# Reordering the prologue of a delta-rule attention and mixture-of-experts kernel

## The chip, the cores and the metric

The kernel runs on one core of a Trainium2 chip. The metric is the device time in microseconds (us) of one execution, and a comparison uses the median of several runs. Five engines work side by side, each with its own instruction stream: TensorE (PE, matrix products), VectorE (DVE), ScalarE (ACT), GpSimd (POOL) and SyncE (SP, which here only issues DMAs). They meet in semaphores: an instruction adds to one, and an engine waits until one has reached a value. An engine carries out its instructions in the order in which they are written.

## The reference

Three stages follow each other. The first is a delta-rule attention over 768 tokens for 4 x 8 heads of 48 features; per head and token:

```
k_n = k / (|k| + 1e-6)
y[t] = q[t] @ state
state = state + beta[t] * outer(k_n[t], v[t] - state.T @ k_n[t])
```

The second (`_moe_ref`) sends all 3072 tokens of 384 features through 4 experts, relu(x @ w1[e]) @ w2[e], and adds them with normalised probabilities as weights. The third (`_moe2_ref`) chooses one of 8 experts for each token by a normalised score and applies that one alone, times a gate.

## The kernel before

The sequence is cut into 6 chunks of 128 tokens, which stand in the code as 32 units (2 half-chunks of 64 tokens x 16 pairs of heads). For a chunk the kernel does this:

- It loads squared-norm input (`sq`), keys (`kT`, `kN`), queries (`QP`) and values (`vN`). ACT squares, DVE sums (`sums`), ACT takes a root (`norm_root`), and DVE turns it into the scalings `brn` and `gamma` (`norms`).
- PE forms the Gram products of the keys (`gram`), which DVE scales into `L` (`system`). `diagonal` transposes the 32 x 32 diagonal blocks of all units into `Lblk`, `start_inverse` and `invert` invert them in 62 dependent steps (on DVE for chunk 0, on POOL for the others), and `back` transposes the inverse into `TT` and `Dn`.
- PE then builds the off-diagonal part of the inverse in two rounds. `first_products` goes through ACT's copies into `z1`, `second_products` through ACT's copies into `TT`; ACT's `move_early` copies a block inside `TT` beside them. POOL's `values` scales `vN`.
- A scan over the two half-chunks follows: `solved` (PE), `deltas` (ACT), `changes` (PE), `state` (DVE), `outputs` (PE), `x_high`/`x_low` (ACT, DVE), and `recalled`/`residual` (PE, DVE) between the half-chunks. DVE's `masked` scales the `scores` that the outputs use.

For chunk 0 all this is a prologue that runs alone, in the order written by hand at the end of each engine's function and with wide forms of the scan's steps (`wide_...`). For the other chunks it is spread over the slots of the main loop, which has 6 x 32 = 192 steps. A step n is the first product `up(n)` of one weight block with 512 tokens, and `down(n - 1)`, the second product of the block before. Each weight block is loaded by SP into `raw` (3 buffers), split by ACT into a high part (`w_high`) and by POOL or DVE into a low part (`low`, `w_low`). `EARLY = 4` blocks are split in the prologue; `load_raw(3)` waits until block 0's low part is done.

What sets the order around the change:

- ACT's prologue (end of `scalar`): `squares(0)`, `norm_root(0)`, `raw_products`, `squares(1)`, four times `w_high`, `move_early(0, 0)`, `first_products(0)`, `move_early(0, 1)`, `norm_root(1)`, `second_products(0)`, then `wide_deltas` and `wide_x_high` of both half-chunks, then its half of `move_x(0)`.
- DVE's prologue (end of `vector`): after `back(0)` come `sums(1)`, half of `masked`, `norms(1)` (which waits for ACT's `norm_root(1)`), the other half of `masked`, `wide_first_state`, half of `system(1)`, `wide_residual`, `wide_x_low(0)`, the rest of `system(1)`, `wide_x_low(1)`, `wide_state`, `diagonal(1)`, `probabilities`.
- POOL: `values(0)`, `low(0)` to `low(3)`, then the inverse of chunk 1.
- SP issues all loads on one DMA queue in the order written; ACT has a queue of its own, used before only for its half of `move_x`.
- PE's `keep_clock` multiplies constants into a bank that nobody reads: 30 products of 128 columns before the first Gram products, 55 before `first_products(0)`, 60 after the scan.

`up(0)`, the first main-loop product, waits for `x_mv`, the copies of `move_x(0)`, which in turn wait for the last `wide_x_low`.

Of the kernel before, what the change touches and what calls it, by code (L numbers as in the profile page):

```python
# [13 lines left out]
P = 128  # L14
# [14 lines left out]
def program(nc, keep, k_d, q_d, kn_d, ks_d, vn_d, beta_d, probs_d, w_soft, w_top, emb, tau, out, p_d, xs, table):  # L29
# [264 lines left out]
    def sync(sp):  # L294
# [13 lines left out]
        def load_k(c):  # L308
            if c >= 2:
                sp.wait_ge(ch_mm, UN * (c - 1))  # L310
            if c:
                sp.dma_start(kT[:, c % 2, :, :, :].rearrange("p a c n -> p (a c n)"), k_d[c]).then_inc(k_in[c % 2], 16)
            else:
                half = NPAIR * NCH * HALF // 2
                for a0, arrived in ((0, k_first), (8, k_in[0])):
                    sp.dma_start(kT[:, 0, a0:a0 + 8, :, :].rearrange("p a c n -> p (a c n)"),
                                 k_d[0, :, a0 // 8 * half:a0 // 8 * half + half]).then_inc(arrived, 16)

        def load_v(c):
            if c:  # L320
# [29 lines left out]
            sp.dma_start(xs[t * P + j * ROWS:t * P + j * ROWS + P, :], rows).then_inc(xs_out[j % 2], 16)  # L350

        load_squares(0)
        load_k(0)
        sp.dma_start(beta[:, :, :], beta_d).then_inc(b_in, 16)
        sp.dma_start(en[:, :], emb).then_inc(e_in, 16)
        sp.dma_start(taub[:, 0:1], tau.partition_broadcast(P)).then_inc(e_in, 16)
# [22 lines left out]
        for n in range(NSTEP):  # L379
            t, s = divmod(n, SPT)  # L380
            a = att_slot(t, s)
            if RB + 2 <= n + RB < NSTEP:
                load_raw(n + RB)
            if s % NF == NF - 2 and 2 <= (n // NF) + 1 < NT * E1:
                load_p(n // NF + 1)
            if t == 0:
                if s == 0:
                    load_v(1)
                if s in (2, 4):
                    load_q(sp, 1, (s - 2) // 2)  # L390
                if s == 6:
                    load_kn(1)
                if s in (7, 8):
                    for j in range(2 * (s - 7), 2 * (s - 7) + 2):
                        sp.dma_start(xs[(NT - 1) * P + j * ROWS:NT * P + j * ROWS, :], zrow[:, :]).then_inc(
                            xs_zero, 16)
            if t + 2 < NC:
                late = 8 if t == 0 else 0
                if s == 1 + late:
                    load_squares(t + 2)  # L400
                if s == 4 + late:
                    load_k(t + 2)
                if s == 7 + late:
                    load_kn(t + 2)
                if a == 16:
                    load_v(t + 2)
                if a in (19, 21):
                    load_q(sp, t + 2, (a - 19) // 2)
            if a == 19 and t + 1 < NC:
                move_x(t + 1)  # L410
            if t >= 1 and ROUTE + 3 <= s < ROUTE + 3 + SUB:
                store_rows(t - 1, s - ROUTE - 3)
            if t == NT - 1 and s == 2:
                sp.wait_ge(s_ok, UN * NC)
                sp.wait_ge(xl_ok, UN * NC)
                sp.wait_ge(inv_step, INV_STEPS * NC)
                for f in range(NF):
                    sp.dma_start(rawT[:, f, :], w_top[0, f]).then_inc(rawT_in[f], 16)
            if t == NT - 1 and 20 <= s < 20 + HEAD:
                if s == 20:  # L420
                    sp.wait_ge(scattered[0], 16 * SUB * (NT // 2))
                    sp.wait_ge(scattered[1], 16 * SUB * (NT // 2 - 1))
                head_slots(sp, s - 20)
# [8 lines left out]
    def gpsimd(pool):  # L432
# [62 lines left out]
        for n in range(NSTEP):  # L495
            t, s = divmod(n, SPT)
            a = att_slot(t, s)
            if EARLY <= n + 2 < NSTEP and not low_by_vector(n + 2):
                low(n + 2)
            if t >= 1 and s == ROUTE + 10:  # L500
                if t == 1:
                    pool.wait_ge(fill_out, 16)
                scatter(t - 1)
            if a == INV_SLOT and t + 2 < NC:
                values(t + 2)
                start_inverse(pool, nc.gpsimd, t + 2)
                invert(pool, nc.gpsimd, t + 2)
            if t == NT - 1 and s == 26:
                for rows_out in xs_out:
                    pool.wait_ge(rows_out, 16 * (NS - SUB) // 2)  # L510
                pool.wait_ge(xs_zero, 16 * (1 + SUB))
                gather(pool, 0)
# [9 lines left out]


    def scalar(act):
        def squares(c):
            if c == 0:
                act.wait_ge(sq_first, 16)
                nc.scalar.activation(sq[:, 0:NPAIR, :], sq[:, 0:NPAIR, :], ACT.Square).then_inc(sq_half, 1)
            act.wait_ge(sq_in, 16 * (c + 1))
            part = sq[:, 0 if c else NPAIR:NU, :]  # L530
            nc.scalar.activation(part, part, ACT.Square).then_inc(sq_ok, 1)
# [108 lines left out]
        def exponent(t):  # L640
            act.wait_ge(r_lgm, t + 1)
            nc.scalar.activation(ex[:, :, :], ex[:, :, :], ACT.Exp).then_inc(r_exp, 1)

        squares(0)
        norm_root(0)
        raw_products()
        squares(1)
        for n in range(EARLY):
            w_high(n)
        move_early(0, 0)  # L650
        first_products(0)
        move_early(0, 1)
        norm_root(1)
        second_products(0)
        for ch in range(NCH):
            for i in range(2):
                wide_deltas(ch, i)
# [80 lines left out]
    def vector(dve):  # L738
# [11 lines left out]
        def norms(c):  # L750
            dve.wait_ge(root_ok, c + 1)
            nc.vector.reciprocal(rroot[:, :], root[:, :]).then_inc(rroot_ok, 1)
            dve.wait_ge(rroot_ok, 2 * c + 1)
            nc.vector.tensor_tensor(rroot[:, :], ssq[:, :], rroot[:, :], ALU.mult).then_inc(rroot_ok, 1)
            dve.wait_ge(rroot_ok, 2 * c + 2)
            nc.vector.tensor_tensor(norm[:, :], root[:, :], rroot[:, :], ALU.add).then_inc(norm_ok, 1)
            dve.wait_ge(norm_ok, 2 * c + 1)
            nc.vector.tensor_scalar(norm[:, :], norm[:, :], 0.5, 1e-6, ALU.mult, ALU.add).then_inc(norm_ok, 1)
            dve.wait_ge(norm_ok, 2 * c + 2)
            nc.vector.reciprocal(rn[:, :], norm[:, :]).then_inc(rn_ok, 1)  # L760
            dve.wait_ge(rn_ok, c + 1)
            if c >= 2:
                dve.wait_ge(v_ok, c - 1)
            nc.vector.tensor_tensor(brn[:, c % 2, :], beta[:, c, :], rn[:, :], ALU.mult).then_inc(brn_ok, 1)
            dve.wait_ge(brn_ok, c + 1)
            nc.vector.tensor_tensor(gamma[:, c % 2, :], brn[:, c % 2, :], rn[:, :], ALU.mult).then_inc(gamma_ok, 1)
# [252 lines left out]
            nc.vector.memset(b[:, :], 0.0).then_inc(ps_zero, 1)  # L1019
        start_inverse(dve, nc.vector, 0)  # L1020
        sums(0)
        dve.wait_ge(b_in, 16)
        norms(0)
        for v in FIRST_ORDER:
            system(0, v)
        diagonal(0)
        invert(dve, nc.vector, 0)
        back(0)
        sums(1)
        for v in range(2):  # L1030
            masked(0, v)
        norms(1)
        for v in range(2, VN):
            masked(0, v)
        for i in range(2):
            wide_first_state(i)
        for v in range(2):
            system(1, v)
        for i in range(2):
            wide_residual(i)  # L1040
        for i in range(2):
            wide_x_low(0, i)
        for v in range(2, VN):
            system(1, v)
        for i in range(2):
            wide_x_low(1, i)
        for i in range(2):
            wide_state(i)
        diagonal(1)
# [65 lines left out]
    def tensor(pe):  # L1115
# [72 lines left out]
        def wide_solved(ch, i):  # L1188
            if ch == 0:
                pe.wait_ge(copied, 2)  # L1190
                pe.wait_ge(yy_ok, NCH)
                pe.wait_ge(v_ok, 1)
                pe.wait_ge(gr_ok, VN)
            else:
                pe.wait_ge(r_ok, NB * (i + 1))
                pe.wait_ge(u_ok, 2 * i + 2)
            for a in range(8):
                for rows, far in zip(ROWS_T, ROWS_FAR):
                    u = NPAIR * ch + 8 * i + a
                    rhs = wide_R[rows, 8 * i + a, :] if ch else vN[rows, u, :]  # L1200
                    last = nc.tensor.matmul(wide_u[i][far, a, :], TT[rows, u, :], rhs, start=True, stop=True)
            last.then_inc(u_mm, 2)
# [165 lines left out]

        def keep_clock(b, count):
            for _ in range(count):  # L1370
                nc.tensor.matmul(b[:, 0:P], ones[:, :], ones[:, :], start=True, stop=True)

        pe.wait_ge(r_iota, 1)
        keep_clock(bank[4], 30)
        pe.wait_ge(ps_zero, PS_ZEROS)
        for v in FIRST_ORDER:
            gram(0, v)
# [3 lines left out]
            scores(0, ch)  # L1381
        pe.wait_ge(gr_ok, VN)
        pe.wait_ge(inv_step, INV_STEPS - 14)
        keep_clock(bank[3], 55)
        first_products(0)
        second_products(0)
        for i in range(2):
            wide_solved(0, i)
        for i in range(2):
# [2 lines left out]
            wide_outputs(0, i)  # L1392
        for i in range(2):
            wide_recalled(i)
        for i in range(2):
            wide_solved(1, i)
        for i in range(2):
# [1 line left out]
        for i in range(2):  # L1399
            wide_changes(1, i)  # L1400
        pe.wait_ge(xl_ok, UN)
        keep_clock(bank[1], 60)
        pe.wait_ge(s_ok, UN)
        for n in range(NSTEP):
            t, s = divmod(n, SPT)
# [403 lines left out]
```

## Time and profile before

| what | us |
|---|---|
| median of 3 runs (1306.84 to 1308.6) | 1308.48 |
| the profiled execution | 1297.95 |
| its span, first to last instruction | 1296.2 |
| PE busy | 1253.3 (97% of the span) |
| DVE, ACT, POOL busy | 708.7, 514.0, 577.9 |

The profiled execution's own time is 1.75 us above its span and 10.53 us below the median of the runs. A timeline row gives the start, the time from the first start to the last end of the merged instructions, engine, line, operation, output<-input, shape and count; in brackets stands the idle time before them and what ended it. Lines are those of the kernel before.

### The profile page before, as it was taken

To read this page: it belongs to the slowest core of one execution; us is meant where nothing else is said; L and a number is where in the kernel's file an instruction comes from. 1 tells how busy PE (TensorE), PEld (TensorE's weight loads), DVE (VectorE), ACT (ScalarE), POOL (GpSimd) and SP (SyncE) were. 2 spreads that over 40 slices of the span, in tenths; PEclk is the share of its full clock that TensorE was granted. 3 is DMA by queue.
4 is the path that set the end of the run, shared out by engine and by line. 5 is a ranking of instruction groups with operands and counts; after the bars stand their busy time and mean duration, and the time that the engine had idled before them with its cause. 6 is when DMAs were issued, how large, how long until landed. Compare 5 with 4: busy or idle time off the path is not lost.

```text
span 1296.2 us, 29540 instructions
## 1 busy us (share of the span) xinstructions
PE 1253.3 (97%) x12132; PEld 1051.2 (81%) x12132; DVE 708.7 (55%) x1150; ACT 514.0 (40%) x876; POOL 577.9 (45%) x623
## 2 busy tenths in 40 slices
PE   5699999999999999999999999999999999999997
PEld 4688888887788878888787888888888888888886
DVE  8756655557565475655655556422364465625442
ACT  3333442353423543235432344333443344635442
POOL 2366324944359343593426834343454133323322
PEclk7699999999999999999999999999999999999999
DMA  7055225444254333543334333335344215534410
GB/s 250 27 164 186 97 83 146 163 130 82 96 135 162 117 83 96 139 156 117 83 99 127 106 95 76 96 112 199 114 106 141 100 38 198 179 129 134 143 34 31
DMA packets 69313, 154.40 MB, mean 119 GB/s; under 512 B 12305, under 2 KB 28600, under 8 KB 67784
## 3 DMA queue, kind: packets, MB, share of 16 engines
q1 hardware_dynamic: 63976, 141.04, 36.5%
q0 software_dynamic: 4352, 10.45, 2.4%
q8 instruction: 90, 1.47, 0.5%
q10 hardware_dynamic: 864, 1.18, 0.5%
q14 instruction: 31, 0.25, 0.1%
HBM read 139.59 MB, written 11.28 MB: 116 GB/s over the span
## 4 chain that ended last, share of the span: by engine, by line
PE 93%; DVE 3%; issue 1%; DMA 1%; ACT 0%; POOL 0%; SPq 0%; POOLq 0%; DVEq 0%; ACTq 0%
PE bank L1334 11%; PE bank L1335 10%; PE bank L1336 10%; PE bank L1321 10%; PE bank L1323 10%; PE bank L1322 10%; PE bank L1655 8%; PE bank L1670 3%; PE bank L1671 3%; PE bank L1677 3%; PE bank L1289 2%; PE bank L1663 2%; PE bank L1248 2%; PE bank L1139 1%; PE bank L1272 1%
## 5 line engine op out<-in xcount | busy, mean ns | idle before, releaser
L476 POOL TENSOR_TENSOR wsl<-raw,wsh 128x768 fp32r<-128x768 f32 x133 | 245.3, 1845 | 413.9 <-ACT wsh L606 413.8
L880 DVE SCALAR_TENSOR_TENSOR hl<-bank,hh 128x512 fp32r<-128x512 f32 x192 | 132.5, 690 | 391.5 <-ACT hh L610 390.8
L610 ACT ACTIVATE hh<-bank 128x512 fp32r<-128x512 f32 x192 | 114.8, 598 | 551.5 <-PE bank L1323 551.5
L1334 PE MATMUL bank<-hh,wsh 128*128 128x512 f32 x576 | 235.3, 409 | 0.9 <-DVE tmp L910 0.9
L1335 PE MATMUL bank<-hh,wsl 128*128 128x512 f32 x576 | 225.2, 391 | 1.1 <-issue 1.1
L1336 PE MATMUL bank<-hl,wsh 128*128 128x512 f32 x576 | 225.2, 391 | 0.0
L1321 PE MATMUL bank<-xhl,wsh 128*128 128x512 f32 x576 | 224.3, 389 | 0.9 <-DMA xhl<-xhl 0.9
L1322 PE MATMUL bank<-xhl,wsh 128*128 128x512 f32 x576 | 224.1, 389 | 0.0
L1323 PE MATMUL bank<-xhl,wsl 128*128 128x512 f32 x576 | 224.1, 389 | 0.0
L606 ACT ACTIVATE wsh<-raw 128x768 fp32r<-128x768 f32 x192 | 160.7, 838 | 14.2 <-DMA raw<-in_w_soft 14.1
L1334 PEld LDWEIGHTS bank<-hh,wsh 128*128 128x128 f32 x576 | 108.1, 188 | 26.3 <-issue 1.3
L1336 PEld LDWEIGHTS bank<-hl,wsh 128*128 128x128 f32 x576 | 108.1, 188 | 23.8
L1321 PEld LDWEIGHTS bank<-xhl,wsh 128*128 128x128 f32 x576 | 108.1, 188 | 23.7 <-issue 1.1
L1323 PEld LDWEIGHTS bank<-xhl,wsl 128*128 128x128 f32 x576 | 108.1, 188 | 22.6
L1322 PEld LDWEIGHTS bank<-xhl,wsh 128*128 128x128 f32 x576 | 108.1, 188 | 22.6
L1335 PEld LDWEIGHTS bank<-hh,wsl 128*128 128x128 f32 x576 | 108.3, 188 | 20.9 <-issue 1.4
L266 POOL TENSOR_TENSOR outer<-Lblk,Tblk 128x31 f32<-128x31 f32 (+15 forms) x155 | 93.2, 601 | 50.3 <-DVE Lblk L787 38.6
L269 POOL TENSOR_TENSOR Tblk<-Tblk,outer 128x31 f32<-128x31 f32 (+15 forms) x155 | 105.9, 683 | 12.1
L1598 DVE TENSOR_TENSOR hl<-bank,hh 128x512 fp32r<-128x512 f32 x54 | 37.4, 692 | 94.7 <-ACT hh L1547 94.7
L1670 PE MATMUL bank<-wh,hh 128*128 128x384 f32 x216 | 77.4, 359 | 0.0
L1671 PE MATMUL bank<-wl,hh 128*128 128x384 f32 x216 | 73.1, 338 | 0.0
L1507 POOL CAST idx_g<-tab 128x1 int32 (+1 forms) x29 | 5.9, 203 | 141.4 <-PE bank L1649 129.7
(206 smaller groups left out, 1973.3 us busy)
## 6 DMA issues: line engine op xcount, KB each, us to landing
raw<-in_w_soft SPq DMA_DIRECT2D x192, 384.0 KB, 3.1
rawT<-in_w_top SPq DMA_DIRECT2D x64, 384.0 KB, 6.0
QP<-in_q SPq DMA_DIRECT2D x12, 512.0 KB, 6.7
pb<-p_scratch SPq DMA_DIRECT2D x24, 256.0 KB, 3.6
kT<-in_k SPq DMA_DIRECT2D x5, 1024.0 KB, 5.2
vN<-in_vn SPq DMA_DIRECT2D x6, 768.0 KB, 5.0
kN<-in_kn SPq DMA_DIRECT2D x6, 768.0 KB, 5.2
sq<-in_ks SPq DMA_DIRECT2D x5, 768.0 KB, 5.3
```

Source lines behind the costliest of these rows:

```text
L476: nc.gpsimd.tensor_tensor(wsl[:, n % WB, :], raw[:, n % RB, :], f32(wsh[:, n % WB, :]), ALU.subtract).then_inc(wlp_ok, 1)
L606: nc.scalar.activation(wsh[:, n % WB, :], raw[:, n % RB, :], ACT.Copy).then_inc(wh_ok, 1)
L610: nc.scalar.activation(hh[:, n % 2, :], ps_h[n % 2][:, :], ACT.Relu).then_inc(hi_ok, 1)
L880: nc.vector.scalar_tensor_tensor(out=hl[:, n % 2, :], in0=ps_h[n % 2][:, :], scalar=0.0, in1=f32(hh[:, n % 2, :]), op0=ALU.max, op1=ALU.su ...
L1321: nc.tensor.matmul(o, wsh[:, w, cols], x_hi, start=(kk == 0), stop=False)
L1322: nc.tensor.matmul(o, wsh[:, w, cols], x_lo, start=False, stop=False)
L1323: last = nc.tensor.matmul(o, wsl[:, w, cols], x_hi, start=False, stop=(kk == KM - 1))
L1334: nc.tensor.matmul(o, wsh[:, w, cols], hh[:, n % 2, :], start=(f == 0), stop=False)
L1335: nc.tensor.matmul(o, wsl[:, w, cols], hh[:, n % 2, :], start=False, stop=False)
L1336: last = nc.tensor.matmul(o, wsh[:, w, cols], hl[:, n % 2, :], start=False, stop=(f == NF - 1))
L1670: nc.tensor.matmul(ps_y, hh[:, half, toks], wh[par][:, f, W2], start=(f == 0), stop=False)
L1671: nc.tensor.matmul(ps_y, hh[:, half, toks], wl[par][:, f, W2], start=False, stop=False)
```

## The change

The change edits five places. ACT, not SP, issues the two loads of chunk 0's keys. SP issues the next chunks' keys (`load_k`, `load_kn`) some steps earlier in the main loop, and values and queries (`load_v`, `load_q`) later, in slots 19, 20 and 21, where they were in 16, 19 and 21. POOL runs `values` of those chunks behind the inverse. On ACT the fourth `w_high` goes behind `second_products(0)`, and `norm_root(1)` behind that. On DVE `norms(0)` waits for beta only where it uses it, all of `masked` goes ahead of `sums(1)`, and `norms(1)` and `system(1)` go behind `wide_residual` and `wide_x_low(0)`. On PE `wide_solved(0, i)` waits for the copies of its own half alone, and `keep_clock` multiplies 512 columns an instruction: 8, 14 and 15 in the old places, and 2, 3 and 4 in three new ones.

```
 SP
-            if c: ... k_d[c] ... k_in[c % 2]  else: two halves of chunk 0 (k_first, k_in[0])
+            sp.dma_start(kT[:, c % 2, ...], k_d[c]).then_inc(k_in[c % 2], 16)
         load_squares(0)
-        load_k(0)
         sp.dma_start(beta[:, :, :], beta_d).then_inc(b_in, 16)
...
-                if s == 4 + late:
+                if s == 3 + late:
                     load_k(t + 2)
-                if s == 7 + late:
+                if s == 5 + late:
                     load_kn(t + 2)
-                if a == 16:
+                if a == 19:
                     load_v(t + 2)
-                if a in (19, 21):
-                    load_q(sp, t + 2, (a - 19) // 2)
+                if a in (20, 21):
+                    load_q(sp, t + 2, a - 20)
 POOL, slot INV_SLOT
-                values(t + 2)
                 start_inverse(pool, nc.gpsimd, t + 2)
                 invert(pool, nc.gpsimd, t + 2)
+                values(t + 2)
 ACT
+        def first_keys():   # two DMAs: kT pairs 0-7 -> k_first, pairs 8-15 -> k_in[0]
+        first_keys()
         squares(0)
...
-        for n in range(EARLY):
+        for n in range(EARLY - 1):
             w_high(n)
         move_early(0, 0)
         first_products(0)
         move_early(0, 1)
+        second_products(0)
+        w_high(EARLY - 1)
         norm_root(1)
-        second_products(0)
 DVE, norms
+            if c == 0:
+                dve.wait_ge(b_in, 16)
             nc.vector.tensor_tensor(brn[:, c % 2, :], beta[:, c, :], rn[:, :], ALU.mult)
 DVE, prologue
-        dve.wait_ge(b_in, 16)
         norms(0)
...
         back(0)
+        for v in range(VN):
+            masked(0, v)
         sums(1)
-        (masked(0, 0..1), norms(1), masked(0, 2..3))
         for i in range(2):
             wide_first_state(i)
-        (system(1, 0..1))
         for i in range(2):
             wide_residual(i)
         for i in range(2):
             wide_x_low(0, i)
-        (system(1, 2..3))
+        norms(1)
+        (system(1, 0..1))
         for i in range(2):
             wide_x_low(1, i)
+        (system(1, 2..3))
         for i in range(2):
             wide_state(i)
 PE
         def wide_solved(ch, i):
             if ch == 0:
-                pe.wait_ge(yy_ok, NCH)
+                pe.wait_ge(yy_ok, i + 1)
...
         keep_clock: one matmul of b[:, 0:P] -> one of the bank's 512 columns (ones broadcast 4 times)
-        keep_clock(bank[4], 30)
+        keep_clock(bank[4], 8)
...
-        keep_clock(bank[3], 55)
+        keep_clock(bank[3], 14)
         first_products(0)
+        keep_clock(bank[3], 2)
         second_products(0)
+        keep_clock(bank[3], 3)
         wide_solved(0), wide_changes(0), wide_outputs(0), wide_recalled
+        keep_clock(bank[3], 4)
         wide_solved(1), wide_outputs(1), wide_changes(1)
         pe.wait_ge(xl_ok, UN)
-        keep_clock(bank[1], 60)
+        keep_clock(bank[1], 15)
```

Words in brackets stand for the loops over the parts named.

## Rows read from the trace of the kernel before

**Rows 1.** PE's longest wait, us 80 to 1200: releaser, us in total, times, longest.
```profile
PE bank L1280 <- issue: 1.3, 1, 1.3
```

**Rows 2.** The chain of waits, us 0 to 80: start, us, what.
```profile
38.61 2.77 POOL vN L471
...
43.19 2.74 DMA raw<-in_w_soft
...
46.82 1.06 ACT TT L544
```

**Rows 3.** Timeline of DVE, us 0 to 75.
```profile
8.43 0.35 DVE L752 RECIPROCAL rroot<-root 128x32 f32<-128x32 f32 x1 [1.23 <-DMA beta<-in_beta]
...
12.46 0.69 DVE L779 TENSOR_TENSOR L<-bank,gamma 128x512 f32<-128x512 f32 x1 [0.26 <-PE bank L1142]
...
40.35 2.03 DVE L798 STREAM_TRANSPOSE Dn<-Tblk 128x1024 f32<-128x1024 f32 x1
...
44.00 0.96 DVE L748 TENSOR_SCALAR ssq<-ssq 128x32 f32<-128x32 f32 x1
...
50.35 0.35 DVE L752 RECIPROCAL rroot<-root 128x32 f32<-128x32 f32 x1 [2.54 <-ACT root L537]
...
52.24 2.81 DVE L839 TENSOR_TENSOR QP<-bank,upper 64x512 f32<-64x512 f32 x4
58.67 2.34 DVE L804 COPY SU<-bank 48x384 f32<-48x384 f32 x4 [3.62 <-PE bank L1212]
...
64.27 0.56 DVE L823 TENSOR_TENSOR acc<-vN,acc 128x384 f32<-128x384 f32 x1
...
69.00 0.69 DVE L828 TENSOR_TENSOR xhl<-bank,xhl 112x512 fp32r<-112x512 f32 x1 [0.43 <-ACT xhl L575]
...
76.03 0.70 DVE L929 TENSOR_TENSOR tmp<-tmp 24x512 f32<-24x512 f32 x1
```

**Rows 4.** Timeline of ACT, us 0 to 75.
```profile
5.01 0.84 ACT L531 ACTIVATE sq<-sq 128x768 f32<-128x768 f32 x1
...
7.23 0.23 ACT L537 ACTIVATE root<-ssq 128x32 f32<-128x32 f32 x1
...
55.66 0.98 ACT L570 ACTIVATE SU<-bank 64x384 f32<-64x384 f32 x2 [2.08 <-PE bank L1201]
```

**Rows 5.** Timeline of PE, us 26 to 75.
```profile
53.68 3.65 PE L1201 MATMUL bank<-vN,TT 64*64 64x48 f32 x64 [1.34 <-issue]
57.10 2.73 PE L1212 MATMUL bank<-SU,kN 64*48 64x48 f32 x64
59.67 1.78 PE L1233 MATMUL bank<-QP,SU 64*48 64x64 f32 x58
...
61.41 1.91 PE L1220 MATMUL bank<-SU,kT 48*64 48x48 f32 x59
63.76 2.25 PE L1201 MATMUL bank<-acc,TT 64*64 64x48 f32 x64 [0.45 <-DVE acc L823]
...
69.75 3.52 PE L1371 MATMUL bank<-ones 128*128 128x128 bf16 x60
74.19 0.47 PE L1321 MATMUL bank<-xhl,wsh 128*128 128x512 f32 x1 [0.91 <-DMA xhl<-xhl]
```

**Rows 6.** Windows: stretch, us, PE busy (x), PEclk, DMA share, GB/s.
```profile
4.00:5.00 1.00, 0.45 (x5) 1.00 1.04 381
...
55.00:56.00 1.00, 1.00 (x24) 0.50 0.06 16
...
64.00:65.00 1.00, 1.00 (x36) 1.00 0.00 0
```

**Rows 7.** DMA issues of the whole run: queue, count, KB each, median us to landing.
```profile
xhl<-xhl SPq DMA_DIRECT2D x18, 64.0 KB, 5.5
xhl<-xhl ACTq DMA_DIRECT2D x18, 64.0 KB, 2.4
```

**Rows 8.** Timeline of POOL, us 110 to 140: `values` of chunk 1, behind its inverse.
```profile
116.55 2.77 POOL L471 TENSOR_TENSOR vN<-vN,brn 128x1536 f32<-128x1536 f32 x1
```

More of the change, by code:

```diff
@@ L310, in load_k @@
                 sp.wait_ge(ch_mm, UN * (c - 1))
[L311 to L317, printed above, removed]
+            sp.dma_start(kT[:, c % 2, :, :, :].rearrange("p a c n -> p (a c n)"), k_d[c]).then_inc(k_in[c % 2], 16)
         def load_v(c):
@@ L352, in sync @@
         load_squares(0)
-        load_k(0)
         sp.dma_start(beta[:, :, :], beta_d).then_inc(b_in, 16)
@@ L400, in sync @@
                     load_squares(t + 2)
-                if s == 4 + late:
+                if s == 3 + late:
                     load_k(t + 2)
-                if s == 7 + late:
+                if s == 5 + late:
                     load_kn(t + 2)
-                if a == 16:
+                if a == 19:
                     load_v(t + 2)
-                if a in (19, 21):
-                    load_q(sp, t + 2, (a - 19) // 2)
+                if a in (20, 21):
+                    load_q(sp, t + 2, a - 20)
             if a == 19 and t + 1 < NC:
@@ L504, in gpsimd @@
             if a == INV_SLOT and t + 2 < NC:
-                values(t + 2)
                 start_inverse(pool, nc.gpsimd, t + 2)
                 invert(pool, nc.gpsimd, t + 2)
+                values(t + 2)
             if t == NT - 1 and s == 26:
@@ L524, in scalar, with first_keys @@
     def scalar(act):
+        def first_keys():
+            half = NPAIR * NCH * HALF // 2
+            for a0, arrived in ((0, k_first), (8, k_in[0])):
+                act.dma_start(kT[:, 0, a0:a0 + 8, :, :].rearrange("p a c n -> p (a c n)"),
+                              k_d[0, :, a0 // 8 * half:a0 // 8 * half + half]).then_inc(arrived, 16)
         def squares(c):
@@ L642, in exponent @@
             nc.scalar.activation(ex[:, :, :], ex[:, :, :], ACT.Exp).then_inc(r_exp, 1)
+        first_keys()
         squares(0)
@@ L647, in scalar @@
         squares(1)
-        for n in range(EARLY):
+        for n in range(EARLY - 1):
             w_high(n)
@@ L652, in scalar @@
         move_early(0, 1)
+        second_products(0)
+        w_high(EARLY - 1)
         norm_root(1)
-        second_products(0)
         for ch in range(NCH):
@@ L763, in norms @@
                 dve.wait_ge(v_ok, c - 1)
+            if c == 0:
+                dve.wait_ge(b_in, 16)
             nc.vector.tensor_tensor(brn[:, c % 2, :], beta[:, c, :], rn[:, :], ALU.mult).then_inc(brn_ok, 1)
@@ L1021, in vector @@
         sums(0)
-        dve.wait_ge(b_in, 16)
         norms(0)
@@ L1028, in vector @@
         back(0)
+        for v in range(VN):
+            masked(0, v)
         sums(1)
[L1030 to L1034, printed above, removed]
         for i in range(2):
             wide_first_state(i)
-        for v in range(2):
-            system(1, v)
         for i in range(2):
@@ L1042, in vector @@
             wide_x_low(0, i)
-        for v in range(2, VN):
+        norms(1)
+        for v in range(2):
             system(1, v)
@@ L1046, in vector @@
             wide_x_low(1, i)
+        for v in range(2, VN):
+            system(1, v)
         for i in range(2):
@@ L1190, in wide_solved @@
                 pe.wait_ge(copied, 2)
-                pe.wait_ge(yy_ok, NCH)
+                pe.wait_ge(yy_ok, i + 1)
                 pe.wait_ge(v_ok, 1)
@@ L1370, in keep_clock @@
             for _ in range(count):
-                nc.tensor.matmul(b[:, 0:P], ones[:, :], ones[:, :], start=True, stop=True)
+                nc.tensor.matmul(b[:, :].rearrange("p (r n) -> p r n", n=P), ones[:, :],
+                                 ones[:, :].unsqueeze(1).to_broadcast([P, 4, P]), start=True, stop=True)
         pe.wait_ge(r_iota, 1)
-        keep_clock(bank[4], 30)
+        keep_clock(bank[4], 8)
         pe.wait_ge(ps_zero, PS_ZEROS)
@@ L1383, in tensor @@
         pe.wait_ge(inv_step, INV_STEPS - 14)
-        keep_clock(bank[3], 55)
+        keep_clock(bank[3], 14)
         first_products(0)
+        keep_clock(bank[3], 2)
         second_products(0)
+        keep_clock(bank[3], 3)
         for i in range(2):
@@ L1394, in tensor @@
             wide_recalled(i)
+        keep_clock(bank[3], 4)
         for i in range(2):
@@ L1401, in tensor @@
         pe.wait_ge(xl_ok, UN)
-        keep_clock(bank[1], 60)
+        keep_clock(bank[1], 15)
         pe.wait_ge(s_ok, UN)
```

## The prediction

> **What bounds the kernel now.** The page comes first: PE is busy for 97% of the span and carries 93% of the chain that ended last. The next view is PE's waits in the main loop: over 1120 us the longest is 1.3 us [rows 1]. So the edits in the main loop have almost nothing to win there, and what the change can win lies ahead of the first `up`, which begins at 74.19 [rows 5]. In the chain of waits [rows 2] the reader sees what fills the prologue after chunk 0's inverse ends at 38.6: POOL scales the values and makes the first low part, only then (43.19) SP loads the fourth weight block, it is there at 45.93, and ACT, standing at its `w_high`, begins `move_early` at 46.82. DVE's view [rows 3] shows that `back(0)` was done at 42.38, and ACT had nothing else to wait for. PE's granted clock [rows 6] is half in 55 to 56 (1.2 GHz) and full in 64 to 65 (2.4 GHz): the same 64 `wide_solved` products take 3.65 us at the one and 2.25 at the other [rows 5].
>
> **After the inverse: the new chain.** I keep before's times to 38.6 and shift them afterwards.
>
> The ACT stall goes: `move_early` follows the first transpose of `back(0)` (40.4, where the second begins) and not the split of the fourth block. What is late next is on DVE. `norm_root(1)` now stands ahead of `wide_deltas` on ACT and waits for `sums(1)`, which stands behind all of `masked`:
> - 42.38 `back(0)` done; `masked` is 8 instructions, 2 x 2.81 = 5.62: 48.0; `sums(1)` 2.7 (42.3 to 44.96, right behind `back(0)` before): 50.7; root 0.23 plus hand-over, 51.0 [rows 3, 4].
> - Beside that, PE and ACT do the two product rounds. From `move_early` (46.82) to `wide_solved(0)` (53.68) they took 6.9 us [rows 2, 5]; from 40.5 that gives 47.4, plus 5 constant products of at most 0.47 at half clock, 2.3: 49.7, and half of `wide_solved` (1.1 to 1.8): 50.8 to 51.5. The narrower wait takes off what the second half's copies need, some 1 us. So the new constant products and the narrower wait cost and win nothing behind the root at 51.0 (at worst 0.5); without that cover they would cost 2.3. The fourth `w_high` (before, 45.95 to 46.8) falls into ACT's wait for the root.
> - First `wide_deltas` 0.98: 52.0, against 55.66 + 0.98 = 56.64 before [rows 4].
>
> From there PE's row lengths decide. At half clock: `wide_changes(0)` 2.73 (54.7), outputs 2.3 (between 1.78 x 64/58 = 1.96 at full and some 3.0 at half): 57.0; `wide_recalled` 64/59 x 1.91 = 2.1: 59.1. At full clock the changes take 2.73 x 2.25/3.65 = 1.7 us and follow the second `wide_deltas` (53.0): 53.8, 55.7, 57.8 [rows 5]. `wide_first_state` (2.34, [rows 3]) runs behind each half of the changes and is done by 55.2 to 55.9, beside the outputs. Before, `wide_recalled` ended at 63.32, so 4.2 us are won at half clock and 5.5 at full.
>
> Then come two costs. The 4 new constant products stand between `wide_recalled` and `wide_solved(1)`. A product of 128 columns takes 3.52/60 = 0.059 us at full clock, four times that is 0.235, so 0.94; before, PE waited 0.45 there for the first residual, so 0.5 is added. On DVE, `norms(1)` (50.35 to 52.24, 1.9 us) and two `system` products (1.3, at 0.69 each and overlapping) now stand ahead of `wide_x_low(1)` and what waits for it, `move_x(0)`; they were elsewhere. Between the second residual (64.83) and the last `wide_x_low` (69.00) DVE had 4.2 us [rows 3]; now two `wide_x_low` of the first half, `norms`, two `system` and one `wide_x_low` stand there, 1.3 + 1.9 + 1.3 + 0.6 = 5.1. Of the 0.9 more, 0.5 lies beside the constant products' delay, and 0.4 is added. The rest, from the last `wide_x_low` (69.69) to `up(0)` (74.19), is 4.5 us of copies and stays; 15 wide constant products are 3.5 us, as 60 narrow ones were, and end before the copies land. So `up(0)` moves up by 4.2 - 0.9 = 3.3 at half clock, 4.6 at full. PE idles some 2 us ahead of the changes, as it idled ahead of `wide_solved(0)` before, which ran at half; so I take 3.8, nearer the lower end.
>
> One cost follows in the loop: DVE now has two `system` products (1.4) more behind the last `wide_x_low`. It was free at 76.73, 2.5 us after `up(0)` began [rows 3]; now at 3.9. The first `h_low` (0.69) is then done at 4.6, where PE wants it behind two `up` of some 2.1 each, at 4.3: 0.3 lost. POOL's inverse of chunk 1 starts as much later beside the loop; it ended at 116.55 [rows 8], and `back(1)` stands in step 11, 11 x 4.1 us behind 74.19, at 119 or later: covered.
>
> **Ahead of the inverse: the key loads on ACT's queue.** Before, one queue carried squares (768 KB), keys (1024 KB), beta (96 KB) in that order. The second squares were there at 5.0 [rows 4], beta at 8.43 [rows 3]: 1120 KB in 3.43 us, 327 KB a us, with the DMA engines full (share 1.04 in 4 to 5, [rows 6]). Now keys and squares are issued at the same moment. That a second queue gets its share is seen in the feature copies: SP's, behind a query load on SP's queue, land in 5.5 us, ACT's in 2.4 [rows 7]. If the queues take turns DMA by DMA, the second squares wait for 512 KB of keys, +1.6 us; at equal bytes for 768 KB, +2.35; at worst for all 1024, +3.1; at best for none. I take +2.0, between the two middle cases. The squares are the path: root at 7.46, `norms`, `system`, inverse. But `norms(0)` was held by beta until 8.43, 0.97 after the root, and that wait goes (beta is now third on its queue and needed 1.4 us later); the last `system` product's wait for PE, 0.26, goes too, since the keys come earlier. So the inverse starts 2.0 - 0.97 - 0.26 = 0.8 later (from 1.0 earlier, where the squares lose nothing and the Gram products bound, to 1.9 later).
>
> The Trainium skill speaks against this edit: "DMA: Bandwidth & Descriptors", section "Issuing engines are not separate DMA queues", says that DMAs of several engines run on the same 16 engines and interleave, and that a second issuing engine saves only issue time; "Queues, rings and completion order" there has each engine take turns between queues packet by packet. By that the squares pay what the keys gain. The trace of before has no row with both queues loaded in full, and the rows of the feature copies agree as far as they go.
>
> **The rest.** Slots of `load_k`, `load_kn`, `load_v`, `load_q` and POOL's `values`: nothing, since no load and nothing of POOL stands among PE's waits there [rows 1]. Fewer constant products also move where PE's code loads stall (1.3 us the longest, [rows 1]): -1 to +1.
>
> **The sum.** 3.8 - 0.3 - 0.8 = 2.7 us gained. The profiled execution (span 1296.2 and 1.75 around it) would go from 1297.95 to about 1295.3; I take the same 2.7 off the median of the runs, which lies 10.53 above that execution: 1305.8. Its own range, from the terms: gain 1 to 5.5, 1303.0 to 1307.5. What a measurement tells from no change is about 0.2%, 2.6 us.
>
> **Rivals.**
> - *The front is free and the clock full*: squares lose nothing (-1.0), PE stays at full clock through the changes: 4.6 - 0.3 + 1.0 = 5.3, 1303.2. For it: ACT's copies landed in 2.4 us beside a loaded queue. Against: DMA share 1.04 while squares and keys moved.
> - *The gain is eaten*: the squares wait for all keys (1.9) and PE runs at half to `wide_solved(1)`, outputs and recalled 1.0 us longer each: at worst 3.3 - 2 - 0.3 - 1.9 = -0.9, with one of the two alone 1.1; middle 0.1, 1308.4. For it: PE at half all through `wide_solved(0)` before [rows 6]. Against: the new constant products fill some of the gaps.
> - *Slower, by the V and Q loads*: in slots 19 to 21 values, feature copies, both query halves and three weight blocks, 768 + 192 + 1024 + 1152 KB, about 3.1 MB, queue on SP. At 327 KB a us that is 9.6 us in 3 steps of 4.1; at the rate of query loads (half of the partitions) some 12. It decides from the point where a weight block lands over two steps (8 us) after its turn: then each of four tiles stalls, at 1.6 us a tile 6.4, and the time is 1308.5 - 2.7 + 6.4 = 1312.2. Against: before, one query load and the copies already shared a slot without a wait of PE.
>
> **Chances.** Forecast 0.50 (0.37 faster, 0.13 within), free front 0.17, eaten 0.23 (0.20 within, 0.03 slower), V and Q 0.08, and 0.02 for a slower case not named. Faster 0.54, same 0.33, slower 0.13. The likeliest is the forecast, 1305.8. The range 1301.9 to 1308.9 holds the forecast, the free front and most of the eaten gain.
>
> **What would show it.** In the changed profile: the second half of the squares on ACT at about 7.0 instead of 5.01, and the root at 9.5; the last `system` product ending near 13.9 (13.15 before); inverse end 39.4; `move_early` right behind the first transpose; `wide_deltas` waiting for DVE's `sums(1)` by way of the root, its first at 50.9 plus; a gap of PE ahead of `wide_changes(0)`; `up(0)` near 71.1; PE's waits from there on as before, 0.3 us added at the first `down`. Wrong would be: squares not later; `wide_deltas` waiting for PE and not for the root; waits for `raw` in slots 19 to 21; or a different main loop, since all I claim lies ahead of 75 us.

## The result, and the profile after

| measured beside the kernel before | before, us | the change, us | ratio, 95% interval |
|---|---|---|---|
| first measurement (6 runs of each) | 1308.18 | 1300.02 | 0.9947, 0.9931 to 0.9963 |
| `g3_after` (25 runs of before and 7 of the change) | 1300.1 | 1296.6 | 0.9971, 0.9959 to 0.9982 |
| `i2_after` (23 and 11 runs) | 1301.58 | 1296.85 | 0.9964, 0.9953 to 0.9976 |

The change is faster, by 6.9 us (4.8 to 9.0) in the first measurement, where 2.7 were forecast; its 1300.02 lies below 1301.9, the lower end of the range. In the two later measurements, each on a chip of its own, it is faster by 3.8 us (2.3 to 5.3) and 4.7 us (3.1 to 6.1). These gains come from the ratio and its interval; the ratio is not the quotient of the two medians, which lie 8.2 us apart in the first measurement. Ratios compare fast runs alone; one run of `g2_pad20` below, 1563.96 us at a granted clock of 0.744, was slow. The profiled execution after took 1299.68 us, near its median. That of before had taken 1297.95, 10 us under the median of the runs of before.

In DVE's timeline after, two places matter. At the start beta is no longer what DVE waits for [rows 3]; it waits for ACT's squares and root. After the inverse, `masked` stands ahead of `sums(1)` (L747 at 49.93).

```profile
9.05 0.95 DVE L747 TENSOR_REDUCE ssq<-sq 128x16 f32<-128x768 f32 x1 [1.30 <-ACT sq L530]
10.59 0.35 DVE L753 RECIPROCAL rroot<-root 128x32 f32<-128x32 f32 x1 [0.37 <-ACT root L536]
...
15.00 1.90 DVE L790 STREAM_TRANSPOSE Lblk<-L 128x1024 f32<-128x1024 f32 x1
40.37 1.94 DVE L798 STREAM_TRANSPOSE TT<-Tblk 128x1024 f32<-128x1024 f32 x1
...
44.25 5.65 DVE L842 TENSOR_TENSOR QP<-bank,upper 64x512 f32<-64x512 f32 x8
49.93 1.75 DVE L747 TENSOR_REDUCE ssq<-sq 128x32 f32<-128x1536 f32 x1
```

ACT's timeline after answers to [rows 4]. The second squares begin at 8.17 (5.01 before), `move_early` follows the first transpose at 42.35, the fourth split lies behind the copies, and then ACT waits 2.85 us for `sums(1)`, and only behind that come the `wide_deltas`.

```profile
8.17 0.84 ACT L530 ACTIVATE sq<-sq 128x768 f32<-128x768 f32 x1 [1.41 <-DMA sq<-in_ks]
...
42.35 1.06 ACT L543 ACTIVATE TT<-TT 32x1024 f32<-32x1024 f32 x1 [10.48 <-DVE TT L798]
...
48.92 0.84 ACT L605 ACTIVATE wsh<-raw 128x768 fp32r<-128x768 f32 x1
52.61 0.23 ACT L536 ACTIVATE root<-ssq 128x32 f32<-128x32 f32 x1 [2.85 <-DVE ssq L749]
52.87 1.98 ACT L569 ACTIVATE SU<-bank 64x384 f32<-64x384 f32 x4
```

PE's timeline after answers to [rows 5]: `wide_solved(0)` now at full clock (2.07), then a gap of 3.47 us, then the changes at half clock (2.80; the granted clock is 0.50 from 53 to 57), the 4 new constant products, and `up(0)` at 72.71.

```profile
48.36 2.07 PE L1201 MATMUL bank<-vN,TT 64*64 64x48 f32 x64
53.90 2.80 PE L1212 MATMUL bank<-SU,kN 64*48 64x48 f32 x64 [3.47 <-ACT SU L569]
56.49 2.88 PE L1233 MATMUL bank<-QP,SU 64*48 64x64 f32 x58
...
61.17 1.04 PE L1371 MATMUL bank<-ones 128*128 128x512 bf16 x4
62.14 2.07 PE L1201 MATMUL bank<-acc,TT 64*64 64x48 f32 x64
...
72.71 0.47 PE L1321 MATMUL bank<-xhl,wsh 128*128 128x512 f32 x1 [1.00 <-DMA xhl<-xhl]
```

So 1.5 us of the prologue are won against that one trace of before, and yet the span is 1.7 us longer: the main loop took 3.2 us more. The largest piece of that is in one step (a step is counted from the first product of one `up` to that of the next): in step 49 PE stood still for 2.19 us in the middle of a run of small products, and the large products behind it ran at half clock (0.43 us from start to start, 0.23 otherwise). That step took 4.0 us more than before's. The next fence shows it in PE's timeline, the one after in the windows (clock in the fourth number).

```profile
317.98 0.26 PE L1280 MATMUL bank<-SU,kN 64*48 64x48 f32 x4
320.43 0.26 PE L1272 MATMUL bank<-SU,kT 48*64 48x48 f32 x2 [2.19 <-issue]
...
322.63 0.63 PE L1334 MATMUL bank<-hh,wsh 128*128 128x512 f32 x1
323.06 0.63 PE L1335 MATMUL bank<-hh,wsl 128*128 128x512 f32 x1
```

```profile
318.00:320.00 2.00, 0.23 (x17) 1.00 0.64 257
320.00:322.00 2.00, 1.57 (x33) 0.91 0.28 100
322.00:324.00 2.00, 2.00 (x6) 0.50 0.60 187
```

One pair of traces could therefore not explain the gain. What follows compares the prologues of all traces, and times.

### The profile page after: what moved, and what is told of

It reads as the page before. It is cut to its first block, busy times and chain, and to the rows that moved or that the text cites. A ratio compares the mean times of both kernels' runs of the same rounds, so it can differ in the third digit from the quotient of the medians.

```text
span 1297.9 us, 29342 instructions
## 1 busy us (share of the span) xinstructions
PE 1259.5 (97%) x12033; PEld 1047.2 (81%) x12033; DVE 711.1 (55%) x1150; ACT 514.0 (40%) x876; POOL 575.4 (44%) x623
## 4 chain that ended last, share of the span: by engine, by line
PE 89%; DVE 2%; issue 1%; DMA 1%; ACT 0%; POOL 0%; POOLq 0%; DVEq 0%; ACTq 0%; SPq 0%
PE bank L1334 11%; PE bank L1336 10%; PE bank L1335 10%; PE bank L1321 10%; PE bank L1322 10%; PE bank L1323 10%; PE bank L1659 8%; PE bank L1674 3%; PE bank L1675 3%; PE bank L1681 3%; PE bank L1289 2%; PE bank L1248 2%; PE bank L1667 2%; PE bank L1272 1%; PE bank L1356 1%
## 5 line engine op out<-in xcount | busy, mean ns | idle before, releaser
L269 POOL TENSOR_TENSOR Tblk<-Tblk,outer 128x31 f32<-128x31 f32 (+15 forms) x155 | 100.5, 649 | 12.1
L888 DVE TENSOR_TENSOR wsl<-raw,wsh 128x768 fp32r<-128x768 f32 x59 | 68.4, 1159 | 7.4 <-ACT wsh L605 5.2
```

## The experiments

Each line of times gives this kernel's median against that of before beside it, and the ratio.

**`e1_prologue`**: the change with the main loop's `load_k`, `load_kn`, `load_v`, `load_q` and `values` as before. 

> The change without its main-loop edits (load_k, load_kn, load_v, load_q and POOL's values stand where they stood before); the prologue is the changed one, and PE's instruction stream is exactly that of the change. Theory A (main-loop stalls of PE that the trace calls issue, 1 to 2 us each plus products at half clock behind them, fall elsewhere because PE's stream is 99 instruction pairs shorter): the gain stays, 1300 +- 2. Theory B (the gain is made by the V, Q and K loads and values): only the prologue's 1.5 us is left, 1306.5 +- 1. Theory C (the profile's 1.5 us of the prologue is all there is and the rest is scatter between executions): not to be told from the change within 2 us, and both near 1306.

1296.15 against 1301.18, 0.9960 (0.9945 to 0.9975), 5.2 us (3.3 to 7.2). The gain stays without the main-loop edits, and it is more than the prologue's 1.5 us of B and C: both fall as far as one chip shows.

**`e2_loop`**: those edits alone.

```
-                if a == 16:
+                if a == 19:
                     load_v(t + 2)
```

> The main-loop edits alone on the kernel before; prologue and PE's stream as before. Theory A: 1308 +- 1.5, no gain. Theory B: 1302 +- 1.5, that is the change without its prologue. Theory C: 1308 +- 1.5.

1301.31 against 1301.18, 0.9998 (0.9985 to 1.0010). Nothing, as A and C said. PE's stream is that of before here, and its trace has the stall of before in step 112 (7.40 us), but not the one in step 80 (5.85 us, against 7.20).

**`e3_narrow`**: the kernel before with wide constant products in the three old places.

```
-        keep_clock(bank[3], 55)
+        keep_clock(bank[3], 14)
```

> The kernel before with the constant products of the three old places alone made 512 wide (8, 14, 15 for 30, 55, 60): PE's stream is 108 instruction pairs shorter and hardly a microsecond is moved in the prologue. Theory A: a time that differs from 1308 by 3 us or more, most likely near 1301, with the stalls in the main loop at other steps. Theory B: 1308 +- 1.5. Theory C: 1308 +- 1.5.

1299.46 against 1301.18, 0.9983 (0.9971 to 0.9995): 2.2 us faster (0.7 to 3.8), of the sign that A gives and less than its 3 us. In PE's waits (us 80 to 1200, releaser, total, times, longest) the kernel before has two stalls called issue, that of [rows 1] in step 112 and this one in step 80:

```profile
PE bank L1335 <- issue: 1.1, 1, 1.1
```

In `e3_narrow` both are gone:

```profile
PE bank L1248 <- DVE SU L875: 2.1, 3, 0.7
PE bank L1334 <- DVE tmp L910: 0.9, 1, 0.9
PE bank L1671 <- ACT hh L1548: 0.7, 1, 0.7
```

**`e4_keys_sp`**: the change with the keys back on SP's queue.

```
         load_squares(0)
+        load_k(0)
...
-        first_keys()
```

> The change with chunk 0's key loads back on SP's queue behind the squares. All theories: the second squares begin near 5.0 instead of 8.17, beta does not hold the reciprocal any more, the inverse begins 2.5 to 3 us sooner than in the change (near 14.2 instead of 16.9), and up(0) comes at 69.9 instead of 72.7; the time is 2.5 to 3 below the change, 1297.2, if nothing in the main loop is moved by it.

1296.11 against 1301.18, 0.9964 (0.9949 to 0.9978). The second squares (4.99) and `up(0)` (70.06) came as expected; the inverse began 1.7 us sooner and not 2.5 to 3 (`Lblk` at 13.3, held by the Gram products). The time did not follow: the ratio lies among the change's own (0.9947 to 0.9971), and the median equals `e1_prologue`'s.

**`g1_pad108`** and **`g2_pad20`** move PE's instruction stream without moving work: small products ahead of PE's wait for the inverse.

```
         pe.wait_ge(gr_ok, VN)
+        for _ in range(108):   # g1, on e3_narrow; 20 in g2 and 64 in i3, on before
+            nc.tensor.matmul(bank[3][:, 0:BLK], ones[:, :], ones[:, 0:BLK], start=True, stop=True)
         pe.wait_ge(inv_step, INV_STEPS - 14)
```

> The kernel before with the 512-wide constant products (as e3_narrow, 0.17% faster than before), and 108 products of 32 columns put in ahead of PE's wait for the inverse, which cost nothing there and bring PE's instruction stream behind them back to the place that it has in the kernel before. Theory A (where PE's code blocks end in the main loop makes the 1.7 us): the gain is gone, the same as before within 0.7 us, and the stalls of 1.1 to 1.3 us called issue near 480 and 646 us are back. Theory E (the wide products themselves, by the clock or the prologue, make it): 1.7 us faster than before, as e3_narrow.

1300.85 against 1300.1, 0.9996 (0.9985 to 1.0007): no gain, though this interval overlaps that of `e3_narrow`, taken on another chip. The stalls are back where before has them:

```profile
PE bank L1280 <- issue: 1.4, 1, 1.4
PE bank L1334 <- DVE tmp L910: 0.9, 1, 0.9
PE bank L1335 <- issue: 0.9, 1, 0.9
```

> The kernel before, its narrow constant products kept, with 20 products of 32 columns put in at the same place. 20 and the 108 that e3_narrow takes out make 128 products, 256 instructions of 64 bytes, 16 KB, the size of one packet of the queue that loads PE's code. Theory A: the code blocks end at the same places of the main loop as in e3_narrow, so it is faster than before by about 1.7 us (1 to 2.5), without the stalls near 480 and 646 us. Theory E: the same as before.

1301.98 against 1300.1, 1.0014 (1.0002 to 1.0025): the two stalls went, as A expects, but another came (L1272, 0.9 us), `up(0)` in its trace was late (77.15), and the time went the other way, against A. That the same places come back every 128 products is not shown.

**`g3_after`**, the change again: 

> The change itself beside the others on one chip. If the parts add up (prologue 2.9 us sooner at the first up over the profiles so far, 72.1 against 75.0 on average, 1.7 to 2.2 from the shorter stream, main-loop edits 0): 5 us faster than before, like e1_prologue (-0.40%). If the main-loop edits matter beside the changed prologue: 7 us, as in the first measurement (-0.53%).

0.9971, in the table above: 3.8 us, nearer to the sum of the parts than to 6.9.

**`g4_pro_keys_sp`**: `e4_keys_sp` without the main-loop edits. 

> The changed prologue with the key loads back on SP's queue, and without the main-loop edits. If the queue is worth the 1.4 to 2.6 us by which the first up of e4_keys_sp came sooner (70.06 against 72.71 and 71.49): 1.4 to 2.6 us below e1_prologue and the change, 6.5 to 7.5 us below before. If the front costs nothing in the end (e4_keys_sp was no faster than e1_prologue, 1296.11 against 1296.15): the same as the change.

1294.65 against 1300.1, 0.9953 (0.9939 to 0.9967): 6.1 us below before, 1.9 below the change beside it. `up(0)` at 70.31. Two things differ from the change, the keys and the main-loop edits, so the 1.9 us are not the queue's alone. In the marks the queue costs: `Lblk` begins at 13.3 in `e4_keys_sp` and here, and at 14.4 to 15.0 in the six traces with the keys on ACT's queue. In time the pairs that differ in the queue alone show nothing beyond their intervals: this kernel and `e1_prologue` (0.9960), `e4_keys_sp` and the change, and `i1_best_loop` (0.9932) and `h1_sums_first` (0.9931) below.

**`h1_sums_first`**: the change with `sums(1)` ahead of `masked`.

```
+        sums(1)
         for v in range(VN):
             masked(0, v)
-        sums(1)
```

> The change with DVE's sums(1) put back ahead of masked. Theory P (the prediction's: after the ACT stall goes, the first wide_deltas waits for norm_root(1), which waits for sums(1) behind masked): the root comes near 45 and not 52.8, PE's wait of 3.5 us ahead of wide_changes goes down to 1 us or less, wide_deltas begins near 49.5 (52.9 in the change), and up(0) comes 2 to 3.4 us sooner, some 2 to 3 us in the time. Rival Q (PE and ACT's copies are as late anyway): wide_deltas begins at 51.5 or later and the time is the change's.

1293.06 against 1302.92, 0.9931 (0.9916 to 0.9945): 9.0 us below before. ACT's root no longer waits, and PE's gap ahead of the changes is 0.52 us; the first fence is ACT's timeline, the second PE's:

```profile
48.45 0.84 ACT L605 ACTIVATE wsh<-raw 128x768 fp32r<-128x768 f32 x1
49.20 0.21 ACT L536 ACTIVATE root<-ssq 128x32 f32<-128x32 f32 x1
49.44 1.99 ACT L569 ACTIVATE SU<-bank 64x384 f32<-64x384 f32 x4
```

```profile
50.48 1.93 PE L1212 MATMUL bank<-SU,kN 64*48 64x48 f32 x64 [0.52 <-ACT SU L569]
52.24 1.79 PE L1233 MATMUL bank<-QP,SU 64*48 64x64 f32 x58
...
67.48 0.47 PE L1321 MATMUL bank<-xhl,wsh 128*128 128x512 f32 x1 [1.13 <-DMA xhl<-xhl]
```

Rival Q falls. The root itself came at 49.2, not near 45: the fourth split stands ahead of it on ACT, and ACT was busy from 41.9 on. `wide_deltas` begins at 49.44, as expected, and the products behind the shorter gap stay at full clock (1.93 and 1.79 for 2.80 and 2.88), so `up(0)` came 4.4 to 5.2 us sooner than in the change's three traces, more than expected. The granted clock is 1.00 from 51 to 57, where the change has 0.50 from 53 to 57.

**`h2_best`**: `g4_pro_keys_sp` and `h1_sums_first` together. 

> The changed prologue with keys on SP's queue and sums(1) ahead of masked, without the main-loop edits. If both act on one chain (front 1.5 to 2 us, deltas 2 to 3 us): up(0) near 67.5 and 8 to 9 us below before (g4_pro_keys_sp: 6.1 below).

1291.35 against 1302.92, 0.9917 (0.9901 to 0.9932). `up(0)` at 65.59, 2 us sooner than expected.

**`h3_no_new_clock`**: the change without the constant products 2, 3 and 4. 

> The change without the three new groups of constant products (2, 3 and 4). By the prediction the first two are hidden and the 4 ahead of wide_solved(1) add 0.5 us at full clock: up(0) 0.5 sooner, if the clock ahead stays. Rival R: they hold the clock, and without them second_products, wide_solved(0) or wide_changes run at half clock for longer: up(0) 0.5 to 2 us later. PE's stream is only 9 products shorter, so the main loop should be as in the change.

1297.29 against 1302.92, 0.9959 (0.9944 to 0.9974), not to be told from the change, nor is `up(0)` at 72.02 (71.86 to 72.71). `wide_solved(0)` ran at half clock without them, in the gap that the root leaves anyway:

```profile
47.84 3.65 PE L1201 MATMUL bank<-vN,TT 64*64 64x48 f32 x64
54.14 2.80 PE L1212 MATMUL bank<-SU,kN 64*48 64x48 f32 x64 [2.65 <-ACT SU L569]
```

**`h4_before`**: the kernel before, for a second trace. 

> The kernel before, unedited, for a second trace of it: the profile that the prediction rests on is 10 us below the median of the runs that stood beside it, and its inverse began at 13.19 (Lblk), where four traces with the same front gave 13.8 to 14.9. If that trace was an unusually quick one: Lblk at 13.8 to 14.9 and up(0) at 74.6 to 76 here, with the last system product waiting for PE's Gram products by 0.5 us or more. If not: 13.2 and 74.2.

1302.93 against 1302.92, 0.9997 (0.9984 to 1.0010). Its front was as quick as in the first trace (`Lblk` 13.27, `up(0)` 74.16), so in this the trace read was not unusual for this kernel. It showed something else: the stall at step 112 was 1.55 us here, and this time the clock fell behind it (PE's timeline, then the windows):

```profile
647.70 0.29 PE L1280 MATMUL bank<-SU,kN 64*48 64x48 f32 x3 [1.55 <-issue]
...
650.24 0.63 PE L1336 MATMUL bank<-hl,wsh 128*128 128x512 f32 x1
```

```profile
646.00:648.00 2.00, 0.45 (x15) 1.00 0.13 45
...
650.00:652.00 2.00, 2.00 (x7) 0.50 0.44 158
```

Step 112 took 8.94 us instead of 7.40. The same stall of 1.28 us in the first trace had kept the full clock.

**`i1_best_loop`**: `h2_best` with the main-loop edits. 

> h2_best with the change's main-loop edits put back (V, Q, K loads and POOL's values as in the change). Theory L (those edits cost about 0.1% beside the changed prologue, as e4_keys_sp against g4_pro_keys_sp and g3_after against e1_prologue hint): 1.3 us slower than i4_best beside it. Theory B (they win): 1 us or more faster. Neither: within 0.7 us.

1292.76 against 1301.58, 0.9932 (0.9912 to 0.9953).

**`i4_best`**: `h2_best` again. 

> h2_best again, on the chip of i1_best_loop and i2_after: 0.83% below before if the first measurement stands, and 4.5 to 6 us below the change.

1290.58 against 1301.58, 0.9920 (0.9899 to 0.9940). `i1_best_loop` is 2.2 us slower, with overlapping intervals. From `up(0)` to the end the two traces took 1222.1 and 1221.8 us, and 2.0 us lie ahead of `up(0)`, where the edits change nothing: `Lblk` began at 15.55 in the one and at 13.51 in the other. So no cost of the main-loop edits is shown.

**`i2_after`**, the change a third time: 

> The change a third time: 0.53% and 0.29% below before so far. If a gain of 3.1 in the prologue and 1.2 in the main loop is all, 0.30 to 0.38% (4 to 5 us); if the first measurement's 6.9 us holds on other chips, 0.5% or more.

0.9964, in the table above: 4.7 us, within what was expected of the parts.

**`i3_pad64`**: the kernel before with 64 of the small products. 

> The kernel before with 64 products of 32 columns ahead of its wait for the inverse, where they cost nothing: PE's stream behind them is shifted by half of the 128 products that g2_pad20 and e3_narrow add up to. Theory A (the place of the stream alone decides which steps stall): the stalls of 1.1 to 1.5 us at steps 80 and 112 (near 480 and 646 us) are gone or stand at other steps, the prologue is as before (up(0) 74.2 to 76), and the time is within 2 us of before, lower where no new stall takes their place. Theory F (those stalls belong to the code of these steps, not to the place): they are there as in the kernel before.

1300.8 against 1301.58, 0.9996 (0.9981 to 1.0010). The stalls at steps 80 and 112 are gone, so theory F falls. That the place alone decides is not shown: in `e2_loop` the stall of step 80 went with the stream unmoved. A wait of 1.1 us for ACT at 1078 us and a late `up(0)` (76.06) stand against it, and the time is the same.

## Why the prediction was wrong

The prologue went nearly as the prediction worked it out; the miss lies behind it. Marks of all traces, in us, by the kind of prologue:

| prologue | `Lblk` begins | `up(0)` | `Lblk` to `up(0)` |
|---|---|---|---|
| as before (before, `e2`, `e3`, `g1`, `g2`, `h4`, `i3`) | 13.19 to 14.86, mean 14.0 | 74.16 to 77.15, mean 75.3 | 61.3 |
| changed (after, `e1`, `g3`, `i2`) | 14.37 to 15.00, mean 14.7 | 71.49 to 72.71, mean 72.2 | 57.5 |

The first row mixes kernels. The two traces of the kernel before itself both had a quick front (13.19 and 13.27), and in `g2` and `i3` `up(0)` stood 2.3 and 1.5 us for the feature copies, where the other five stood 0.9 to 1.05. From the kernel before's own two traces alone, against the three of the change, 3.2 us are won after the inverse, 1.4 lost ahead of it, and 1.8 won in all.

- *The stall of ACT, and the next bound: right.* After the inverse 3.8 us were forecast; 3.8 are won by the table (61.3 - 57.5), 3.2 by the kernel before's own traces. The forecast chain put the root at 51.0, and at 52.8 with the 1.8 us by which the inverse ended later in that trace (40.37 against 38.56); it ended at 52.84. `h1_sums_first` shows that `sums(1)` behind `masked` was the bound.
- *Half clock ahead of the changes: right* (2.80 for 2.73); the outputs, 2.88 for 2.3, were taken 0.6 too short. *The four constant products: right* (0.9 from the end of `wide_recalled` to `wide_solved(1)`, 0.45 before). *DVE's new order: 0.2 for 0.4*, from the start of `wide_solved(1)` to the last `wide_x_low` 6.1 us, 5.9 before. *The first `down`: 0.15 to 0.5 for 0.3*, by the start of its last three products behind `up(0)`.
- *The keys on ACT's queue: a cost, as forecast*, of 0.7 by the table and 1.4 by the kernel before's own traces, for 0.8. The squares paid the worst case (second squares at 8.17, +3.2, where 2.0 were taken): their load takes 6.9 us to land against 3.7. The Trainium skill's page "DMA: Bandwidth & Descriptors", section "Issuing engines are not separate DMA queues", says that DMAs run on the same 16 engines and interleave, whichever engine started them. The trace agrees: the keys gained next to nothing, their halves landed at 6.22 and 8.48, 6.40 and 8.18 before. So the last `system` product's wait for PE went not because the keys came earlier, as the prediction has it, but because the scalings came later (first product at 12.48, 10.32 before). That 0.7 stands beside 0.8 is luck: the prediction reckoned from a front at 13.19, and in five of seven traces `Lblk` began at 13.8 or later, held by the Gram products.
- *The sum of the prologue*: 3.8 - 0.8 = 3.0 forecast, 75.3 - 72.2 = 3.1 by the table, 1.8 by the kernel before's own traces.

The step that failed is the last one of the sum, "I take the same 2.7 off the median of the runs", together with "The rest": nothing for the main loop, and "-1 to +1" for what fewer constant products do to the stalls of PE's code. The median lay 10.53 above the trace read, no row shows what those 10.53 us are, and the step lets them stay as they were. What the runs show in its place:

- The gain is 6.9, 3.8 and 4.7 us in the three measurements. The prologue accounts for 1.8 to 3.1 of it.
- A shift of PE's stream moves the stalls. The two traces of before have them in steps 80 and 112 (7.2 to 7.3 and 7.4 to 8.9 us); in every trace with another place of the stream these steps take 5.85 to 6.0, and `g1_pad108`, which restores the place, has them again (6.9 and 7.5). Two steps behind, in 82 and 114, 0.7 to 1.0 come back as waits for DVE's `state`. Net that is 1.0 to 1.4 us against the first trace.
- These stalls are waits for code. There are nine of 0.8 us or more in the main loops of all traces (`before` 2, `h4` 2, `g1` 2, `e2`, `g2` and `after` 1 each), and each of them ends 1.1 to 1.5 us after a packet of 16 KB on the instruction queue has landed; some 80 such packets land in a main loop, 15 us apart on average, so that nine such meetings are not chance. For the longest, 2.19 us in step 49 of the change, that packet took 2.6 us, where the median of this trace is 1.1.
- Such a stall costs more than its length when the clock falls behind it: the step took 4.0 us more in step 49 of the change's first trace, 1.5 more in step 112 of `h4_before`. Whether it falls differs between executions of one kernel.
- In time, the shifts measured from 2.2 us faster (`e3_narrow`) over nothing (`i3_pad64`) to 1.8 slower (`g2_pad20`), all without the two stalls. A term of -1 to +1 was too narrow for that, and the time does not follow the two stalls.
- In sum the traces show no shorter main loop: from `up(0)` to the end the four with before's place of the stream (`before`, `h4`, `e2`, `g1`) took 1222.8 us on average, the other 14 took 1222.9 (1221.2 to 1225.2).

With 1.8 to 3.1 from the prologue, 1.0 to 1.4 from those steps and 0.3 lost at the first `down`, the sum is 2.5 to 4.2. That lies within the intervals of the two later measurements, but the part of those steps is not borne out by the sums of the main loop, and the forecast 2.7 lies within the first of these intervals as well.

The 6.9 of the first measurement stays open: its interval begins at 4.8. In that measurement the change too was slower than later (1300.02 against 1296.6 and 1296.85), and five of six runs of before lay at 1306.8 or higher, 4 to 8.5 us above before's later medians (1300.1 to 1302.92). That falls of the clock made these runs slow is not shown: no trace of so slow a run exists. What is on record speaks against it. Beside the experiments before was run 93 times: the 13 runs at 1304 us or more had a granted clock of 0.982 on average, the same as the 80 faster ones. By an estimate from these times, a run that loses 4 us of 1300 to half clock is at half for 8 us, which takes 0.003 off its mean granted clock, and that would show.

The rivals: "free front" fell with the squares at 8.17, "eaten" with the prologue's 1.8 to 3.1 us, and the V and Q loads neither won nor lost (`e2_loop`).

## What to carry to other kernels

Ask of a removed wait what ends last in its place, and then move that as well: here `sums(1)`, put ahead of work that nobody waited for yet, moved `up(0)` by 4.4 to 5.2 us, where 2.7 were forecast for the whole change. The fastest kernel here is `h2_best`: keys on SP's queue, `sums(1)` first, the main loop as before, 0.83% and 0.80% below before. Of these three only `sums(1)` is shown to matter in time by an edit of its own. Where a microsecond matters, take several traces of the kernel before and set the one that is read against the median of its runs; a trace 10 us under it does not hold what the runs lose.

## What was not expected of the hardware

- Putting instructions into PE's stream where PE waits anyway moved stalls of 0.9 to 1.6 us that the trace calls issue, hundreds of us later. All nine such stalls in the main loops ended 1.1 to 1.5 us after a 16 KB packet of the instruction queue had landed. The place of the stream is not all: with the stream of before, `e2_loop` had only one of the two.
- A stall of 1.55 us in the midst of small products was followed by half clock (0.50 in 650 to 652), stalls of 1.28 and 1.39 us at the same place (the first trace, `g1_pad108`) by full clock (1.00 in 648 to 652); the products behind the first took 0.43 us each instead of 0.23.
- The front of one and the same prologue differs from run to run: `Lblk` began between 13.2 and 14.9 us in seven traces. With the keys on ACT's queue the spread was 14.4 to 15.0 in six traces, with the changed prologue and the keys on SP's 12.8 to 15.6 in five.
